# One recurrence, gated layer and slot mixture: GpSimd's products, the settling, the maxima and x's first third in other places

### What does this kernel compute?

```python
def attention(r, k, v, w, u):                 # B, H, S, D = 4, 8, 768, 48
    for t in range(S):
        cur = einsum('bhd,bhe->bhde', u[None] * k[:, :, t], v[:, :, t])
        y[:, :, t] = einsum('bhd,bhde->bhe', r[:, :, t], state + cur)
        state = w[:, :, t, :, None] * state + einsum('bhd,bhe->bhde', k[:, :, t], v[:, :, t])

x = y as (3072 tokens, 384)
h = x @ w_in                                  # 384 x 2048
x = (h * cos(h)) @ w_out                      # 2048 x 384
logits = x @ phi                              # 32 slots
d = softmax(logits, over tokens); c = softmax(logits, over slots)
slots = d.T @ x                               # 8 experts x 4 slots
slots = per expert relu(slots @ w1) @ w2      # 384 -> 1024 -> 384
out = c @ slots                               # float32
```

### Which lines change?

GpSimd's k_end waits for a new semaphore that VectorE raises with the seed, where it waited for the suffix products before. GpSimd makes the diagonal blocks A with two index selections (one for each half) of the broadcast diagonal in place of one multiplication by the identity, and they wait for r_end's last product as well. Settling (the load of the verdict and the branch) stands ahead of the gate of its slot, where it stood behind it; decays and scale stand last in their slot. The maxima on VectorE stand in slot 2, where they stood in slot 3. The first third of the next tile's x is split into high and low parts in slot 8 (slot 10 for tile 1), the rest where it was. In tile 0 the steps of tile 1's quads have other slots, and the loads for its first quad stand ahead of tile 0's moves of y. The low part of w_in comes ahead of the attention in GpSimd's slots of tile 0.

```diff
--- before.py
+++ after.py
@@ -71,13 +71,14 @@
 QUAD_STEPS = 12
 
 
-SECOND_SLOTS = [[-2, -2, -1, -1, 0, 1, 4, 5, 5, 6, 7, 7, 2, 2, 2, 1], [1, 4, 5, 6, 7, 8, 9, 10, 11, 11, 13, 13, 6, 7, 8, 9]]
+SECOND_SLOTS = [[-2, -2, -2, -1, -1, 0, 2, 3, 4, 4, 5, 6, -1, 0, 0, 1], [1, 4, 4, 5, 6, 7, 8, 9, 10, 10, 11, 12, 5, 6, 7, 8]]
 
 
 DIAG_PRODUCTS = QUAD_STEPS
 DIAG_SUM = QUAD_STEPS + 1
-DECAYS = 1
+DECAYS = 2
 SCALE, BOUNDS = 2, 4
+K_END = 2
 PREFIX = 3
 READING = 4
 SPREAD = QUAD_STEPS + 2
@@ -118,9 +119,11 @@
 XQ = 16 * len(PIECES) // QUADS
 
 
-def x_out_slot(T):
-
-    return SLOTS - 1 if T < 2 else SLOTS - 2
+def x_parts(T, slot):
+
+    if slot == (10 if T == 1 else 8):
+        return (0,)
+    return (1, 2) if slot == (SLOTS - 1 if T < 2 else SLOTS - 2) else ()
 
 
 KV_AT = [(0, PAIRS * P), (0, PAIRS * P + PAIRS * D), (1, PAIRS * P)]
@@ -143,7 +146,7 @@
 
 
 PB_USES, PB_READS = 3, 2
-FOLD_PE, FOLD_DVE, FOLD_ACT, TURN_PE, TURN_DVE, SUM_PE, SUM_DVE = 2, 3, 3, 4, 5, 7, 8
+FOLD_PE, FOLD_DVE, FOLD_ACT, TURN_PE, TURN_DVE, SUM_PE, SUM_DVE = 2, 2, 3, 4, 5, 7, 8
 
 HALF = DM // 2
 PAIRS_OUT = NT * CH // 8
@@ -420,6 +423,7 @@
         flag_full = sem("flag_full")
         verdict_done = sem("verdict_done")
         suffix_done = sem("suffix_done")
+        seed_done = sem("seed_done")
         k_end_done = sem("k_end_done")
         ends_done = sem("ends_done")
         a_done = sem("a_done")
@@ -600,10 +604,10 @@
             load_weights(0)
             load_mixed()
             load_weights(1)
+            load_quad(1, 0)
+            load_products(1, 0)
             move_y(0, 0)
             move_y(0, 1)
-            load_quad(1, 0)
-            load_products(1, 0)
             load_tokens(1, 0)
             load_quad(1, 1)
             load_products(1, 1)
@@ -681,7 +685,7 @@
             def keys(T, q):
 
                 products_of_last(pool, T, q)
-                wait_apart(pool, (suffix_done, T, QUADS, q + 1), (kr_in[q], T - 1, 32, 32))
+                wait_apart(pool, (seed_done, T, QUADS, q + 1), (kr_in[q], T - 1, 32, 32))
                 g.tensor_tensor(k_end[:, :], kT[q][:, :], zs[q][:, :], ALU.mult).then_inc(k_end_done, 1)
 
             def diagonal_products(T, q):
@@ -693,17 +697,19 @@
             def diagonal_blocks(T, q):
 
                 wait(pool, diag_done, T, QUADS, q + 1)
+                wait(pool, ends_done, T, QUADS, q + 1)
                 y_of_last(pool, T, q)
-                g.tensor_tensor(
-                    A[:, :, :, :, :].rearrange("p h c a n -> p h (c a) n"),
-                    ident[:, :].rearrange("p (a b n) -> p a b n", a=1, b=1).broadcast_to([P, 2, CHUNKS, P]),
-                    diag[q][:, :, :, :].rearrange("p c (a o) h -> p h (c a) o", o=1).broadcast_to([P, 2, CHUNKS, P]),
-                    ALU.mult).then_inc(spread, 1)
+                for hh in range(2):
+                    last = g.affine_select(
+                        out=A[:, hh, :, :, :].rearrange("p c a n -> p (c a) n"),
+                        in_=diag[q][:, :, :, hh:hh + 1].rearrange("p c a o -> p (c a) o").broadcast_to([P, CHUNKS, P]),
+                        compare_op=ALU.is_equal, fill=0.0, base=0, pattern=[[0, CHUNKS], [-1, P]], channel_multiplier=1)
+                last.then_inc(spread, 1)
 
             def attention(T, q, step):
                 if step == DIAG_PRODUCTS:
                     diagonal_products(T, q)
-                if step == DECAYS + 1:
+                if step == K_END:
                     keys(T, q)
                 if step == SPREAD:
                     diagonal_blocks(T, q)
@@ -736,11 +742,11 @@
 
             def tile_steps(mid):
                 for slot in range(SLOTS):
-                    for T, q, step in quads_at(mid, slot):
-                        attention(T, q, step)
                     if mid == 0:
                         for b in POOL_PARTS.get(slot, []):
                             low_of_weights(b)
+                    for T, q, step in quads_at(mid, slot):
+                        attention(T, q, step)
 
             first_tile()
             for slot in range(FIRST_SLOT, 0):
@@ -823,14 +829,13 @@
                     act.wait_ge(turned_full, DK * b + k + 1)
                     a.copy(wout_t[:, k, b * FW:(b + 1) * FW], TURN_BANKS[k][:, :]).then_inc(turned_read, 1)
 
-            def x_out(T, slot):
-                if slot == x_out_slot(T):
+            def x_out(T, dks):
+                for dk in dks:
 
                     wait(act, h_full, T - 2, UNITS, UNITS)
-                    for q in range(QUADS):
+                    for q in range(QUADS if dk else 1):
                         wait(act, x_in[q], T, XQ, XQ)
-                    for dk in range(DK):
-                        a.copy(x_hi[T % 2][:, dk, :], x_raw[:, dk, :]).then_inc(x_hi_done, 1)
+                    a.copy(x_hi[T % 2][:, dk, :], x_raw[:, dk, :]).then_inc(x_hi_done, 1)
 
             def turns(T, n):
                 wait(act, h_full, T, UNITS, n + 1)
@@ -887,7 +892,7 @@
                     if late is not None and slot == 1:
                         logits_out(late)
                     if mid < NT - 1:
-                        x_out(mid + 1, slot)
+                        x_out(mid + 1, x_parts(mid + 1, slot))
                     for T, q, step in quads_at(mid, slot):
                         attention(T, q, step)
                     if n is not None:
@@ -900,7 +905,7 @@
                         post(late, slot)
 
             first_tile()
-            x_out(0, x_out_slot(0))
+            x_out(0, range(DK))
             for slot in range(FIRST_SLOT, 0):
                 for T, q, step in quads_at(0, slot):
                     attention(T, q, step)
@@ -1407,7 +1412,7 @@
                     dve.wait_ge(scaled_done, scaled_by(T - 1, q))
                 v.scalar_tensor_tensor(sigma[q][:, :], ptot[q][:, :], P_LEAST, ptot[q][:, :], ALU.is_lt, ALU.max).then_inc(chain, nth(own))
                 chained()
-                v.reciprocal(start[:, ::P], sigma[q][:, :]).then_inc(chain, nth(own))
+                v.reciprocal(start[:, ::P], sigma[q][:, :]).then_inc(seed_done, 1)
 
             def bounds(q):
                 v.tensor_reduce(wmax[q][:, 0:1], zp[q][:, :], X, ALU.max, apply_absolute_value=True).then_inc(chain, nth(own))
@@ -1420,7 +1425,7 @@
                     y_made(dve, T - 1, q)
                 elif T:
                     dve.wait_ge(first_full[q], Y_MADE)
-                chained()
+                wait(dve, seed_done, T, QUADS, q + 1)
                 v.tensor_tensor_scan(r_end[q][:, :], zp[q][:, :], start[:, :], 0.0, ALU.mult, ALU.add).then_inc(chain, nth(own))
 
             def reading(T, q):
@@ -1454,8 +1459,6 @@
 
                 if step == STATES:
                     states(T, q)
-                if step == SCALE:
-                    scale(T, q, seed)
                 if step == PREFIX:
                     prefix(T, q, seed)
                 if step == READING:
@@ -1468,9 +1471,6 @@
                     wait(dve, flag_full, T - 1, QUADS, q + 1)
                     with nc.allow_low_precision(reason="whole numbers up to FLAG_GOOD"):
                         v.tensor_reduce(verdict[q][:, :], pb[0:1, 0:FLAGS], X, ALU.add).then_inc(verdict_done, 1)
-                if step == LOAD_VERDICT:
-                    wait_apart(dve, (verdict_done, T, QUADS, q + 1))
-                    good[q] = dve.value_load(verdict[q][0:1, 0:1], min_val=0, max_val=FLAG_GOOD)
                 if step == DIAG_SUM:
                     diagonal_sum(T, q, r_tok)
                 if step == TRIANGLE:
@@ -1508,9 +1508,13 @@
             def decays_late(T, q, step):
                 if step == DECAYS:
                     decays(T, q)
+                if step == SCALE:
+                    scale(T, q, seed)
 
             def settle(T, q, step):
                 if step == SETTLE:
+                    wait_apart(dve, (verdict_done, T, QUADS, q + 1))
+                    good[q] = dve.value_load(verdict[q][0:1, 0:1], min_val=0, max_val=FLAG_GOOD)
                     was_read(dve, T, use_of(q, "a2h0"))
                     was_read(dve, T, use_of(q, "a2h1"))
                     general_path(T, q, ab, A, seed, good[q])
@@ -1620,12 +1624,11 @@
                     dve.sem_clear(gen_m)
                     dve.sem_clear(gen_s)
 
-            def x_low(T, slot):
-                if slot == x_out_slot(T):
-                    for dk in range(DK):
-                        wait(dve, x_hi_done, T, DK, dk + 1)
-                        v.tensor_tensor(x_lo[T % 2][:, dk, :], x_raw[:, dk, :], x_hi[T % 2][:, dk, :].bitcast(F32), ALU.subtract)\
-                         .then_inc(x_lo_done, 1)
+            def x_low(T, dks):
+                for dk in dks:
+                    wait(dve, x_hi_done, T, DK, dk + 1)
+                    v.tensor_tensor(x_lo[T % 2][:, dk, :], x_raw[:, dk, :], x_hi[T % 2][:, dk, :].bitcast(F32), ALU.subtract)\
+                     .then_inc(x_lo_done, 1)
 
```

(8 more changed lines are left out.)

### What does the profiler show before the change?

How to read it: one execution, slowest core, us unless ns; L and a number is a source line. 1 busy time by engine, 2 the same in 40 slices (tenths; PEclk the granted TensorE clock), 3 DMA queues, 4 the chain that set the end, 5 groups by cost and what they waited for, 6 DMA issues and landing times.

```text
span 618.1 us, 10160 instructions
## 1 busy us (share of the span) xinstructions
PE 498.5 (81%) x3916; PEld 353.3 (57%) x3916; DVE 373.1 (60%) x754; ACT 314.8 (51%) x577; POOL 149.3 (24%) x82
## 2 busy tenths in 40 slices
PE   2867859787988798879897988798979899767674
PEld 2755546565666666656675666566756675522352
DVE  8826474846686668666777687767766343412122
ACT  1263536456556655655576556655765685721111
POOL 3701555505041504150414041404120000000000
PEclk9996979979998999899899999998999999958988
DMA  8926226404050405040504050405000089919918
GB/s 321 320 58 243 78 84 215 144 0 158 24 180 1 156 25 180 1 155 26 177 4 159 21 178 3 158 24 179 1 16 5 21 324 391 362 47 326 372 46 278
DMA packets 44663, 84.36 MB, mean 136 GB/s; under 512 B 4032, under 2 KB 25664, under 8 KB 44608
## 3 DMA queue, kind: packets, MB, share of 16 engines
q1 hardware_dynamic: 44608, 83.62, 39.9%
HBM read 74.17 MB, written 4.72 MB: 128 GB/s over the span
## 4 chain that ended last, share of the span: by engine, by line
DVE 33%; PE 33%; ACT 16%; issue 8%; DMA 5%; DVEq 1%; SPq 1%; POOL 1%; POOLq 0%; ACTq 0%
PE hb L1159 15%; DVE ang L1633 5%; DVE zs L1396 4%; PE pb L1220 4%; ACT ang L842 4%; DVE r_end L1424 4%; ACT ang L844 3%; DVE G L1642 3%; DVE sigma L1408 3%; DMA over_att<-w_dram 3%; ACT ang L837 3%; DVE wmax L1413 2%; DVE state L1532 2%; DVE A L1435 2%; PE tp L1169 2%
## 5 line engine op out<-in xcount | busy, mean ns | idle before, releaser
L1159 PE MATMUL hb<-win,x_hi 128*128 128x512 f32 x576 | 196.1, 422 | 8.6 <-DVE x_lo L1627 8.6
L1159 PEld LDWEIGHTS hb<-win,x_hi 128*128 128x128 f32 x576 | 104.5, 195 | 45.8 <-issue 16.8
L1159 PE MATMUL hb<-win,x_lo 128*128 128x512 f32 x288 | 116.7, 405 | 0.0
L1642 DVE SCALAR_TENSOR_TENSOR G<-ang,hb 128x512 f32<-128x512 f32 x96 | 65.5, 683 | 83.1 <-ACT ang L844 83.1
L1633 DVE SCALAR_TENSOR_TENSOR ang<-ang,hb 128x512 f32<-128x512 int32 x96 | 65.4, 682 | 72.0 <-ACT ang L837 70.7
L837 ACT ACTIVATE ang<-hb 128x512 int32<-128x512 f32 x96 | 56.9, 593 | 80.1 <-PE hb L1159 80.1
L685 POOL TENSOR_TENSOR k_end<-kT,zs 128x768 f32<-128x768 f32 x14 | 25.7, 1837 | 273.4 <-DVE zs L1396 251.8
L842 ACT ACTIVATE ang<-ang 128x512 f32<-128x512 f32 x96 | 60.6, 631 | 60.2 <-DVE ang L1633 59.3
L1169 PE MATMUL tp<-ident,G 128*128 128x128 f32 x384 | 59.6, 278 | 24.2 <-ACT gT L851 15.3
L1169 PEld LDWEIGHTS tp<-ident,G 128*128 128x128 f32 x384 | 46.6, 144 | 37.3 <-DVE G L1642 24.8
L1159 PEld LDWEIGHTS hb<-win,x_lo 128*128 128x128 f32 x288 | 56.0, 194 | 13.9
(11 more groups left out here) (225 smaller groups left out, 677.8 us busy)
## 6 DMA issues: line engine op xcount, KB each, us to landing
over_att<-w_dram SPq DMA_DIRECT2D x5, 1536.0 KB, 14.6
zs<-zs_dram SPq DMA_DIRECT2D x16, 384.0 KB, 3.3
zp<-zp_dram SPq DMA_DIRECT2D x16, 384.0 KB, 4.5
kT<-k_by_channel_dram SPq DMA_DIRECT2D x16, 384.0 KB, 5.0
rT<-r_by_channel_dram SPq DMA_DIRECT2D x16, 384.0 KB, 6.0
over_win<-w_dram SPq DMA_DIRECT2D x4, 1536.0 KB, 13.9
v_tok<-v_by_token_dram SPq DMA_DIRECT2D x16, 288.0 KB, 3.2
r_tok<-r_by_token_dram SPq DMA_DIRECT2D x16, 288.0 KB, 3.1
```

The costliest lines, as they stand in the source:

```text
L1159: last = t.matmul(hb[n % HBANKS][:, :], x[T % 2][:, k, c * P:(c + 1) * P], win[:, b, w, k, :], start=(m == 0), stop=(m == 3 * DK - 1))
L1642: v.scalar_tensor_tensor(G[(T * UNITS + n) % GRING][:, :], ang[n % HBANKS][:, :], 1.0, hb[n % HBANKS][:, :], ALU.subtract, ALU.mult).then_ ...
```

### What were the times without the change?

| | before |
|---|---|
| time, median of 3 | 620.47 us |
| profiled execution | 619.86 us, span 618.1 us |
| granted TensorE clock, mean | 0.947 |
| TensorE busy | 498.5 us (81%) |
| VectorE busy | 373.1 us (60%) |
| ScalarE busy | 314.8 us (51%) |
| GpSimd busy | 149.3 us (24%) |
| k_end on GpSimd, one | 1837 ns, 14 times |
| blocks A on GpSimd, one | 2796 ns, 14 times |
| prefix scan r_end on VectorE, one | 2300 ns, 16 times |

### What was expected?

TensorE sets the pace in steady tiles but idles about 8 us per tile; of a 4.5 us ceiling 2.2 to 2.8 us were kept, 13 to 17 us over six tiles, giving 606.5 us, range 599 to 616 us.

### What happened to the run time?

The kernel now needs 5.4% less time.

| | before | after |
|---|---|---|
| time, median | 620.53 us (4 runs) | 587.28 us (4 runs, 586.38 to 587.69) |
| span of the profiled execution | 618.1 us | 584.6 us |
| TensorE busy | 498.5 us (81%) | 493.4 us (84%) |
| VectorE busy | 373.1 us (60%) | 369.5 us (63%) |
| GpSimd busy | 149.3 us (24%) | 122.5 us (21%) |

The ratio is 0.9464, with a 95% interval of 0.9447 to 0.9481: 33.3 us faster (620.53 us times the ratio is 587.3 us). The forecast was 606.5 us, and the range began at 599 us.

A forecast was written before the change was run, and what follows sets the result against it.

The forecast's parts named there:

- The direction: Whole kernel: predicted faster with chance 0.88, same 0.06, slower 0.06.
- the two waits: TensorE in steady tiles: waits for lT and before the Y products, to shrink by 2.3 and some 1.5 us per tile.
- the opening: Start of the kernel, with tile 1's loads ahead of tile 0's moves of y: no gain booked.
- the last 100 us: End of the kernel: said not to be touched by the change.
- The discount: Steady tiles: idle time moves partly to the next wait, so half to two thirds kept, 2.2 to 2.8 us per tile.
- ceiling of 4.5 us a tile: Steady tiles: sum of the gains for lT, Y and gT before any reduction, 4.5 us per tile.
- the lT term: Steady tiles: maxima one slot earlier bring lT forward by more than TensorE's wait, worth 2.3 us per tile.
- Y was booked at 1.5: Steady tiles: settling ahead of the gate shortens the wait before Y, some 1.5 of 2.3 us per tile.
- gT was booked at 0.7: Steady tiles: TensorE's wait for gT shrinks by some 0.7 of 1.6 us per tile.
- The collision: VectorE's sigma (1.78 us) held inside GpSimd's k_end; moving k_end behind the seed takes 1.6 us per quad off VectorE's chain.
- The blocks: GpSimd: index selection shortens what it does beside the prefix scan; no time given.
- The rival: Slower kernel, 623 us: early loads delay tile 0's x, k_end stalls another vector operation, later gates hold TensorE; slower chance 0.06.

### Why was the prediction wrong: the gain came out twice as large?

**The main cause.** The change took away two waits of TensorE on VectorE's order of work: 13.7 us for lT, the exponentials of the tile before, and 12.4 us ahead of the Y products, in the six steady tiles, both to nothing. The maxima, from which lT is made, came to stand ahead of the suffix scans, and settling (the branch that TensorE waits for ahead of Y) came ahead of the gate. With the maxima in slot 2 and settling ahead of the gate, and nothing else, the kernel before gained 19.8 of the 33.3 us. Put back alone in the changed kernel, the maxima cost 12 us and settling 10 us (each with an interval of 4 us to either side). The other 13.5 us come from the rest of the change together. The suffix scans, which the change moved one slot later, belong to them: with the two moves alone they still stood ahead of the maxima, and 5.5 us of the wait for lT were left. What their later place alone is worth was not measured. GpSimd's diagonal blocks belong to them too: one product of 2.76 us in place of the two selections of 0.87 us each costs 17 us when it alone is put back. The wait for r_end, 7.7 us with the two moves alone, is not in the changed kernel, and not in it with the blocks' product put back either. So it was not the shorter blocks that removed it. Nor was it k_end on the seed, which alone raised it in the kernel before from 1.3 to 4.0 us. That the blocks, and the products behind them, now wait for r_end's last product is the likely cause, and was not tried alone. The parts do not add up: putting back blocks, maxima, settling and k_end one by one costs 46 us in sum. One reason is the clock, below: in these four runs TensorE's busy time in the steady tiles grew by 19.9 us in sum, where the whole change had saved 8.5.

**The direction and the two waits: right.** The prediction named the waits for lT and ahead of Y as what would shrink, booked nothing for the opening and left the last 100 us untouched. The opening with tile 0 moved by -1.6 us, and what follows tile 7 by -0.6 us.

**The discount: wrong, the step that failed first.** Of a ceiling of 4.5 us a tile it kept half to two thirds, written as 2.2 to 2.8 us (two thirds are 3.0), because idle time "moves partly to the next wait". No row stood behind that share. The two waits went whole, 26.1 us or 4.35 us a tile (the lT term was 2.3 of 2.3, Y was booked at 1.5 and gave 2.1, gT was booked at 0.7 and gave 0.3). What came back was 7.5 us: 5.6 us in the waits for two small results of VectorE, dtok and the flags, and 1.9 us in one for the blocks A. TensorE's idle time fell by 23.0 us, 3.8 us a tile. That alone is a third more than the top of what was booked, and would have put the time at 597.5 us, below the range.

**The clock: a term that was left out.** TensorE's busy time for the same matmuls fell by 8.5 us, 1.4 us a tile. This second term would have been missing even with the full ceiling. The kernel before shows one place where it was lost, in its windows from 295 us on:

```profile
295.00:297.00 2.00, 0.97 (x7) 0.59 (x5) 2.00 (x7) 1.20 (x3) 0.00 (x0) 1.00 0.00 0
297.00:299.00 2.00, 1.64 (x20) 1.24 (x20) 0.64 (x3) 1.30 (x3) 0.00 (x0) 1.00 0.41 82
299.00:301.00 2.00, 0.91 (x10) 0.89 (x12) 1.51 (x5) 0.44 (x1) 0.00 (x0) 0.61 0.62 225
301.00:303.00 2.00, 2.00 (x19) 1.59 (x16) 1.93 (x7) 0.54 (x2) 0.50 (x1) 0.54 0.88 218
303.00:305.00 2.00, 2.00 (x9) 1.57 (x10) 1.56 (x2) 0.41 (x1) 2.00 (x2) 1.00 0.86 286
```

and in its timeline of TensorE, where the same 24 matmuls took 1.52 us half a tile earlier:

```profile
267.54 1.52 PE L994 MATMUL ab<-A,v_tok 128*48 128x128 f32 x24 [1.35 <-DVEq L1517]
...
297.33 0.63 PE L1169 MATMUL tp<-ident,G 128*128 128x128 f32 x4 [1.37 <-ACT gT L851]
300.09 2.80 PE L994 MATMUL ab<-A,v_tok 128*48 128x128 f32 x24 [1.12 <-DVEq L1517]
```

Two waits of 1.37 and 1.12 us stand within 4 us of each other, and behind them the granted clock is near half for some 3 us. The Trainium skill, "TensorE: Matmul & The Clock Gate", Part 1, says that a monitor sets the clock by how busy the engine has lately been; this trace agrees, with 0.54 behind two waits and 1.00 ahead of them. In the changed kernel the second of these waits is gone, and all of its six steady tiles show 1.00. But that the pair of waits is what lowers the clock is not shown. With settling alone put back in the changed kernel the same pair is there, and the matmuls keep their speed:

```profile
168.22 0.63 PE L1174 MATMUL tp<-ident,G 128*128 128x128 f32 x4 [1.35 <-ACT gT L856]
170.97 1.52 PE L999 MATMUL ab<-A,v_tok 128*48 128x128 f32 x24 [1.12 <-DVEq L1521]
```

The granted clock is 1.00 there, and one longer wait in the kernel before, 2.29 us for lT up to 274.07 us, left it at 1.00 too. What else must come together for the clock to fall stays open. With the blocks' product put back, more than half of the loss is of this kind: 11.9 us busy against 7.1 us idle.

**The collision: seen rightly, but not its worth.** The prediction put the late lT and gT down to sigma, the operation of six elements on VectorE that GpSimd's product k_end held for 1.6 us. Sigma did fall to 0.17 us. With k_end started only behind the seed, which follows sigma, and nothing else changed, the kernel before got rid of 9.7 of the 13.7 us of its wait for lT, but only 0.3 us of that for gT, so gT did not hang on it. And the kernel gained only 6.3 us, since the stall went to the prefix scan (3256 ns in the mean for 2624) and other waits grew. With k_end alone started at the suffix products again, the changed kernel lost 7 us: in its steady tiles 2.4 us are idle time and 4.6 us busy time, at a granted clock of 0.95 and 0.97 in two tiles. With the maxima put back behind the scans and sigma still short, TensorE waited 7.8 us for lT again, because the suffix scans of 2.0 us stood ahead as well. With k_end put back and the maxima in their new place no wait for lT came back. So the new order takes this wait away with the collision or without it, and the end of the collision alone does not.

**The blocks: named, and given no time.** The prediction said that the selection shortens what runs beside the prefix scan. In the changed kernel it does not run beside the scan at all, since it waits for r_end's last product, but beside the reduction over zp that follows (263.21 to 264.89 us, with the reduction from 264.19 us). With the product of 2.76 us in its place, the two small flag operations behind the reduction end later, and TensorE's waits for dtok and the flags are 11.7 and 9.2 us in place of 6.6 and 4.9. GpSimd's later products gained as well: the two for r_tok take 1.40 and 1.43 us, where in the kernel before they took 2.16 and 2.19 us in the mean, some of them beside the scan. That is more than half of the 26.4 us by which GpSimd's busy time fell in the steady tiles.

**The rival: half seen.** The prediction's way to a slower kernel, 623 us, had three parts. That k_end would stall another vector operation came true; in the kernel before this brought 2.7 us more of waiting for r_end, in the changed kernel TensorE has no wait for r_end in its list. That the loads put ahead would delay tile 0 shows as 0.6 us at most. That later gates would hold TensorE did not come: the wait for gT fell from 10.7 to 8.7 us.

What stays open: the later place of the suffix scans, the blocks' wait for r_end's last product, x's first third, the other slots of tile 0 and the order of its loads were not undone by themselves. TensorE's wait for x_lo in the steady tiles went from 2.2 to 1.1 us, so its waits give x's first third about a microsecond there. How the 17 us of the blocks split between the length of the product and its being a product of two inputs was not tried either.

### What carries over to other kernels?

When a wait of the bounding engine hangs on one engine's fixed order of work, put the producer ahead of what nobody needs soon, and book the whole wait, less only what the next waits in the list can take back by name. Look at everything that stands between the old and the new place: here two moves, the maxima forward and the suffix scans back, made the order. Then compare the granted clock ahead of the waits and behind them: where it dips, a wait costs idle time and matmul speed both, and the undoing of one part can cost more than its share. Where the clock will dip could not be told here from the length and the spacing of the waits. And a stall between GpSimd and VectorE is best counted by which operation it lands on, and by who waits for that operation.

### What did the runs show of the hardware?

A GpSimd product holds even a vector operation of 2 or 6 elements until it ends: sigma took 1789 ns in the mean in place of 166, the first flags operation 975 in place of 161, the second, of 2 elements, 1.32 us in place of 0.17 with the blocks' product put back. The reduction over 768 elements of zp was not held: with the blocks' product put back it took 0.94 us wholly inside that product of 2.76 us. Nor were ang and G, each of which takes one of its inputs from PSUM, at 680 ns, nor the TENSOR_SCALAR of one element that makes new_max, at 0.20 us inside the blocks' product of the kernel before. The Trainium skill, "SBUF — State Buffer", section "SBUF: two separate sides", calls the shared port pair an exclusive lock that the first to start keeps for its whole instruction, and names the vector operations that take it: those in a 2-port performance mode, and those with two SBUF inputs beside a GpSimd operation that reads SBUF. The trace agrees: the flags operation of 1.24 us ended at 266.3 us, with the r_tok product that ran from 264.86 for 1.40 us. Sigma has two SBUF inputs; the flags operation reads one, and is held all the same.

The hold goes the other way too. With the maxima and settling moved alone, a product for r_tok that started at 267.75 us, inside a prefix scan that ran to 269.40 us, took 2.88 us, where in the changed kernel it takes 1.40 us.

Index selection wrote 768 elements of each partition in 865 ns, so the 1536 of the blocks took 1.7 us, where the product of two inputs took 2763 ns.
